# Score matmuls with the keys' low parts on 64 rows of the array, two tiles of a group in opposite halves

**Profiler page.** How to read it: one execution, slowest core, us unless ns; L and a number is a source line. 1 busy time by engine, 2 the same in 40 slices (tenths; PEclk the granted TensorE clock), 3 DMA queues, 4 the chain that set the end, 5 groups by cost and what they waited for, 6 DMA issues and landing times.

```text
span 1194.6 us, 16923 instructions
## 1 busy us (share of the span) xinstructions
PE 1174.6 (98%) x5763; PEld 1062.5 (89%) x5763; DVE 765.0 (64%) x1354; ACT 643.1 (54%) x1179; POOL 720.7 (60%) x598
## 2 busy tenths in 40 slices
PE   7999999999999999999999999999999989999998
PEld 6769998999999999998999999999999979998998
DVE  7951148887774377776666699882123387779872
ACT  8941146567541366666664566673343435667541
POOL 7968968879854346763556666634599676650000
PEclk8999999999999999999999999999999989999999
DMA  5569996777656678889669888867665642224433
GB/s 158 160 229 323 326 317 226 253 236 237 233 180 208 236 242 247 260 249 278 231 206 293 248 248 258 249 203 250 229 229 170 220 164 85 102 73 177 158 127 109
DMA packets 127863, 257.50 MB, mean 216 GB/s; under 512 B 49824, under 2 KB 59808, under 8 KB 127776
## 3 DMA queue, kind: packets, MB, share of 16 engines
q1 hardware_dynamic: 124176, 250.89, 64.8%
q10 hardware_dynamic: 3600, 5.51, 1.3%
HBM read 187.99 MB, written 52.69 MB: 201 GB/s over the span
## 4 chain that ended last, share of the span: by engine, by line
PE 79%; DVE 9%; ACT 5%; DMA 2%; issue 2%; POOL 2%; SPq 1%; ACTq 0%; POOLq 0%
PE acc L1267 19%; PE acc L1266 19%; PE acc L1268 19%; PE s_ps L1163 3%; PE s_ps L1164 2%; PE acc L1218 2%; PE acc L1417 2%; PE acc L1418 2%; PE acc L1419 2%; DVE scratch L2342 2%; ACT scratch L1830 1%; PE t_ps L1238 1%; DVE t_ps L2340 1%; ACT scratch L1828 1%; PE t_ps L1240 1%
## 5 line engine op out<-in xcount | busy, mean ns | idle before, releaser
L908 POOL TENSOR_TENSOR w_lo<-w_lo_whole,w_hi 128x768 fp32r<-128x768 f32 (+1 forms) x100 | 194.9, 1953 | 30.3 <-ACT w_hi L1674 24.9
L1266 PE MATMUL acc<-x_hi,w_hi 128*128 128x448 f32 x576 | 210.9, 366 | 0.0
L1267 PE MATMUL acc<-x_lo,w_hi 128*128 128x448 f32 x576 | 210.6, 366 | 0.0
L1268 PE MATMUL acc<-x_hi,w_lo 128*128 128x448 f32 x576 | 210.5, 365 | 0.0
L1266 PE MATMUL acc<-h_hi,w_hi 128*128 128x448 f32 x480 | 176.9, 369 | 0.0
L1267 PE MATMUL acc<-h_lo,w_hi 128*128 128x448 f32 x480 | 175.6, 366 | 0.0
L1268 PE MATMUL acc<-h_hi,w_lo 128*128 128x448 f32 x480 | 175.4, 365 | 0.0
L908 POOL TENSOR_TENSOR pt_lo<-pt_lo_whole,pt_hi 128x1344 fp32r<-128x1344 f32 x24 | 74.6, 3110 | 129.2 <-ACT pt_hi L1590 129.0
L1266 PEld LDWEIGHTS acc<-x_hi,w_hi 128*128 128x128 f32 x576 | 108.2, 188 | 9.1 <-issue 0.2
L1267 PEld LDWEIGHTS acc<-x_lo,w_hi 128*128 128x128 f32 x576 | 108.2, 188 | 9.0 <-issue 0.2
L1268 PEld LDWEIGHTS acc<-x_hi,w_lo 128*128 128x128 f32 x576 | 108.2, 188 | 8.7
(11 more groups left out here) (310 smaller groups left out, 2868.7 us busy)
## 6 DMA issues: line engine op xcount, KB each, us to landing
w_lo<-w_pair SPq DMA_DIRECT2D x96, 384.0 KB, 3.9
w_lo_whole<-w SPq DMA_DIRECT2D x88, 384.0 KB, 3.9
w_hi<-w_pair SPq DMA_DIRECT2D x72, 384.0 KB, 4.3
w_pair<-w_lo SPq DMA_DIRECT2D x52, 384.0 KB, 4.4
qk_in_whole<-qk SPq DMA_DIRECT2D x37, 512.0 KB, 6.0
w_pair<-w_hi SPq DMA_DIRECT2D x36, 384.0 KB, 5.1
w_lo<-w_pair SPq DMA_DIRECT2D x21, 512.0 KB, 4.7
w_hi_whole<-w SPq DMA_DIRECT2D x21, 512.0 KB, 3.9
```

What stands on the lines that cost most here:

```text
L908: return e.tensor_tensor(out, whole, f32(hi), ALU.subtract)
L1266: e.matmul(out[:, 0:S], w_hi[u % HI][:, wb, :], a_hi[:, kb, :], start=first, stop=False)
L1267: e.matmul(out[:, 0:S], w_hi[u % HI][:, wb, :], a_lo[:, kb, :], start=False, stop=False)
L1268: return e.matmul(out[:, 0:S], w_lo[u % LO][:, wb, :], a_hi[:, kb, :], start=False, stop=last)
```

**Old kernel.**

- time, median of 3 runs (lowest to highest): 1194.45 us (1193.52 to 1194.84)
- the profiled execution's own time, its span: 1196.44 us, 1194.6 us
- TensorE (PE) busy: 1174.6 us, 98% of the span
- weight loads (PEld) busy: 1062.5 us, 89%
- VectorE, ScalarE, GpSimd busy: 765.0, 643.1, 720.7 us (64%, 54%, 60%)
- share of TensorE in the chain of work that ended last: 79%
- mean granted TensorE clock: 0.993 of full speed

**Task.**

```python
scores = cap * np.tanh(scale * np.matmul(q, k.transpose(0, 1, 3, 2)) / cap)
attn = np.exp(scores - np.max(scores, axis=-1, keepdims=True))
attn = attn / (np.sum(attn, axis=-1, keepdims=True) + 1e-09)
x = np.matmul(attn, v)          # then (batch * seq, 768)
gate = 1.0 / (1.0 + np.exp(-(x @ w_gate)))
x = gate * (x @ w_val) @ w_out
h = x @ w_in
out = (h * np.cos(h)) @ w_out2
```

**Change tried.** For pairs from the seventh on (`pr >= ALONE`), the high and low parts of the queries change places in the tiles with odd numbers: the high parts stand in the lower 64 rows, the low parts in the upper. GpSimd rounds the queries in two instructions, one for the even tiles and one for the odd, each on 64 rows and half of the columns, and the queries always come with their gap (512 columns). Score matmuls of a group are issued with the keys' high parts first, for all its tiles, and then with the low parts. These take only the 64 rows that hold the queries' high parts: rows 0 to 63 for even tiles, 64 to 127 for odd ones; tile 6 keeps 128 rows.

```diff
--- before.py
+++ after.py
@@ -26,6 +26,7 @@
 GROUPS = ((0, 1), (2, 3), (4, 5), (6,))
 NG = len(GROUPS)
 MID = 3
+ODD_TILES = (1, 3, 5)
 LAST = S // P * P
 GAP = P - S % P
 
@@ -295,7 +296,7 @@
 
     def with_gap(pr):
 
-        return is_moved(pr) or pr == EARLY + 2
+        return pr >= ALONE
 
     K_AT = (0, S + GAP)
 
@@ -305,6 +306,16 @@
     def queries(pr, d, of=qk_in):
 
         return of[pr % 2][d][:, 0:S + GAP] if d else of[pr % 2][d][:, KW:KW + S + (GAP if with_gap(pr) else 0)]
+
+    def by_place(q, odd):
+
+        return q.rearrange("p (n two c) -> p n two c", two=2, c=P)[:, :, odd, :]
+
+    def rows_of_low(pr, t):
+
+        if t == TILES - 1:
+            return slice(0, P)
+        return slice(D, P) if t in ODD_TILES else slice(0, D)
 
     def turned(pr, t):
 
@@ -929,8 +940,16 @@
                 e.wait_ge(s_qkld[pr % 2][d], 16 * (pr // 2 + 1))
                 rounded(k_hh[pr % 2][d][:, :], keys(pr, d, qk_whole)).then_inc(s_khi[d], 1)
                 e.wait_ge(s_khi[d], pr)
-                rounded(q_hi[D:P, 0:q.shape[1]], q[D:P, :]).then_inc(s_qhi[d], 1)
-                e.wait_ge(s_qhi[d], pr + d)
+                if pr < ALONE:
+                    rounded(q_hi[D:P, 0:q.shape[1]], q[D:P, :]).then_inc(s_qhi[d], 1)
+                else:
+                    if (pr, d) == (ALONE, 0):
+                        e.wait_ge(s_qk[1], ALONE)
+                        e.memset(by_place(f32(q_hi)[D:P, :], 1), 0.0).then_inc(s_pad, 1)
+                        e.wait_ge(s_pad, PADS + 1)
+                    rounded(by_place(q_hi[0:D, :], 1), by_place(q[0:D, :], 1)).then_inc(s_qhi[d], 1)
+                    rounded(by_place(q_hi[D:P, :], 0), by_place(q[D:P, :], 0)).then_inc(s_qhi[d], 1)
+                e.wait_ge(s_qhi[d], pr + d + max(0, pr - ALONE + 1))
 
             def qk_low(pr, d):
                 q = queries(pr, d, qk_whole)
@@ -1152,6 +1171,17 @@
                     e.wait_ge(s_first_low, g + 1)
                 if g == 2:
                     e.wait_ge(s_qk[1], 1)
+                if pr >= ALONE:
+                    own = [(n, t, d) for n, t in enumerate(GROUPS[part]) for d in range(2) if (t <= MID, t >= MID)[d]]
+                    for n, t, d in own:
+                        e.matmul(to[:, n, 0:S], tile_queries(pr, t, d), k_hh[pr % 2][d][:, keys_of(pr, t)],
+                                 start=(t != MID or d == 0), stop=False)
+                    for n, t, d in own:
+                        rows = rows_of_low(pr, t)
+                        m = e.matmul(to[:, n, 0:S], tile_queries(pr, t, d)[rows, :], keys(pr, d)[rows, keys_of(pr, t)],
+                                     start=False, stop=(t != MID or d == 1))
+                    m.then_inc(s_score, 1)
+                    return
                 for n, t in enumerate(GROUPS[part]):
                     heads = [d for d in range(2) if (t <= MID, t >= MID)[d]]
                     for d in heads:
```

**After the run.** New time over old: 1.0076, so slower.

The changed kernel takes 1203.46 us (median of 4 runs, 1202.60 to 1204.12) against 1194.40 us for the kernel before in 4 runs, a ratio of 1.0076 with a 95% interval of 1.0062 to 1.0089: 9.1 us slower, and outside the predicted range.

The account below looks back on a forecast made before the run. TensorE, busy 98% of the span, was taken as the limit. 54 couples at perhaps 0.12 us saved 6.5 us (10.8 us if whole, 1183.6 us); waits might return a fraction of a microsecond: 1188.5 us, range 1183 to 1199 us.

Parts of the forecast that it names:

- TensorE is the limit, and its time reaches the end: Score matmuls beside products: TensorE, busy 98% of the span, bounds them; time saved reaches the end almost whole.
- couples in opposite halves run side by side: Low score matmuls: 54 couples, at most 10.8 us saved; second load partly exposed, perhaps 0.12 us saved each, 6.5 us.
- going to another shape and back need not cost: Array shape changes: no cost needed, from 128*64 transposes, 0.32 us to the second product matmul, 0.31 us after full ones.
- the likeliest case: Whole kernel: perhaps 0.12 us saved per couple, 6.5 us; 1188.5 us predicted, 0.60 for faster.
- the way to the other side: Half-row borders, 54 groups: emptying twice, 0.34 us against 0.20 us saved, loses 7.6 us, 1202 us; slower 0.20.
- GpSimd's extra instructions do not matter: Query rounding: one more short GpSimd instruction per head, 60% busy, not the limit; waits may cost a fraction of a microsecond.

**Why the prediction was wrong.**

The main cause of the loss is the change of the array's shape. Score matmuls on 64 rows stand between matmuls on 128 rows, and at each of the two borders of such a visit the weight loads wait until the matmuls before are almost out of the array (0.07 us before the end of the last one's record): about 0.2 us more at each border, 0.40 us a visit, paid 54 times. A couple, two matmuls with the keys' low parts in opposite halves, runs side by side and gives back one pitch (the distance between starts in a row of matmuls) of 0.20 us a visit. Locally a group of two tiles, up to the second product matmul behind it, therefore takes 1.21 us instead of 1.01 us, and the kernel 1203.46 us instead of 1194.40 us. With the low matmuls put back on full rows, and everything else of the change kept, the kernel took 1194.89 us, a ratio of 1.0003 to the kernel before (0.9991 to 1.0015).

**That TensorE is the limit, and its time reaches the end: right.** In the profiled executions the 54 groups with a couple became 10.2 us longer, and the kernel took 9.1 us more (7.4 to 10.6 us by the interval), so all of it may have arrived. TensorE's idle time fell from 1194.6 - 1174.6 = 20.0 us to 1200.8 - 1183.1 = 17.7 us, but those two executions lie 6.2 us apart and not 9.1 us, so they do not settle what waits took up. In two runs with more to pay, all 64-row matmuls in the same half and the old order tile by tile, 0.32 and 0.34 of the local 0.39 us a visit arrived; TensorE's idle time was hardly shorter there (17.7 and 17.5 us), and what took up the rest was not traced.

**That couples in opposite halves run side by side: right, and better than forecast.** The prediction expected the second load to be partly exposed, so that 0.12 us of the pitch of 0.20 us would be saved. In the changed kernel's trace the two start together, and so do their loads, of 0.18 us each: the whole pitch is saved. Over the execution, the 144 loads of the low line, at 0.183 us and 0.188 us, come to 126 x 0.183 + 18 x 0.188 = 26.4 us, but the line's load time is 15.5 us, overlap counted once (12.1 + 3.4 us in these rows of the changed kernel's groups by line):

```profile
L1181 PEld LDWEIGHTS s_ps<-qk_in 64*128 64x128 f32 x126 | 12.1, 183 | 16.6 <-issue 16.6
...
L1181 PEld LDWEIGHTS s_ps<-qk_in 128*128 128x128 f32 x18 | 3.4, 188 | 0.3
```

With all 64-row matmuls in the same half the kernel took 1211.33 us, and two of them 0.60 us, from the start of the first to the start of the product matmul behind them, where a couple in opposite halves took 0.40 us. The Trainium skill says in "TensorEngine Tiling (Array Packing)", section "Key Properties", that different tiles of the array can load weights and multiply in parallel; the trace agrees: the two loads of a couple are over in 0.19 us together, and its two matmuls in 0.47 us.

**That going to another shape and back need not cost: this is the step that failed.** It was read from transposes of 128*64, after which the second product matmul starts 0.32 us after the transpose, beside 0.31 us after a full one. That reading stands, in the trace after too, but it is one of columns: the transpose keeps all 128 rows, and the load after it starts together with the transpose, with no hole. The prediction itself said that it was not a reading of rows, and yet let it set the likeliest case. On 64 rows the border is not free: with the old order, tile by tile, so that 64-row and 128-row matmuls alternate, starts lie 0.39 to 0.41 us apart instead of 0.20 us, and the kernel took 1237.76 us. The same section of "TensorEngine Tiling (Array Packing)" in the Trainium skill says that a change of tiling mode drains the TensorE. The trace agrees for the 64-row matmuls, with 0.40 us a visit. That page's section "Available Configurations" lists 128 rows by 64 columns as a mode too; the 128*64 transposes show no such cost, and whether they run in that mode the trace does not say.

**That the way to the other side would be emptying the array twice in each of 54 groups: this was what happened, at nearly its price.** The prediction priced it at a matmul's record less its pitch, 0.37 - 0.20 us, twice: 0.34 us a visit less 0.20 us saved, 7.6 us, 1202 us. It was given too little weight: a chance of 0.20, and a range that ended at 1199 us. The visit costs 0.40 us in the trace and, in the two runs where nothing was saved, 0.32 and 0.34 us at the end of the kernel. That a 64-row matmul is slow by itself is ruled out by the low matmuls issued four times over in each visit: 1245.50 us on half rows, 1268.99 us on full rows.

**That GpSimd's extra instructions do not matter: right.** It worked 7 us longer; with this work kept and the low matmuls back on full rows the kernel took 1194.89 us.

How much of a border is the emptying itself, and how much the load that cannot be taken ahead of it, was not separated. In a two-tile group of the changed kernel the rows show both, one behind the other: on the way in the low loads start 0.30 us after the last high matmul, where a pitch is 0.20 us, and the low matmuls start with them; on the way out the product's load and its matmul start together, 0.40 us after the couple, and the load after that 0.11 us later.

**What to carry to other kernels.**

Two 64-row matmuls in opposite halves of the array do take the time of one, but a visit to that shape between full-size matmuls costs about two pitches of 448 columns, so one couple a visit loses and four win: with every low matmul of these groups issued four times in one visit, the kernel took 1245.50 us on half rows and 1268.99 us on full rows. From these figures, 0.40 us a visit and 0.20 us a couple, two couples would break even, an estimate that no run tested. Count the borders before the couples, and gather the half-row work into few long visits; here 126 visits of one matmul each, with nothing side by side, cost 42.4 us. When a risk is priced from rows and the only evidence against it is a row of another kind, give the risk its weight.

**What the runs showed that was not expected.**

Changing the number of columns of the stationary operand (128*64 transposes among 128*128 matmuls) leaves no mark of a size that can be seen here, 0.32 beside 0.31 us, while changing the number of rows costs about 0.2 us at each border. A matmul's record also grows at a border, from 0.37 to 0.47 us, on the first full-size one after a visit as well as on the half rows; inside a long visit the median record is 0.364 us (the run with four rounds), so the longer record belongs to the border and not to the half rows.

VectorE's normalising multiply (`prob<-prob,recip`, 84 of them, the same instruction in every kernel) had a mean of 1044 ns in the kernel before, 1206 ns in the changed one, 1038 ns with the low matmuls back on full rows, and 1181 ns with four rounds of them on full rows. So it is not tied to the half rows; what lengthens it was not looked into, and no run shows that it costs time.
